# Value matmuls of the fourth key block, 256 columns wide in one bank, with an addition on VectorE

**Profile.** One profiled execution on the slowest core, in us unless ns is written; L12 is line 12 of the kernel. 1 busy time (PEld: TensorE's weight loads), 2 busy tenths in 40 slices (PEclk: granted clock), 3 DMA queues, 4 the chain that ended last, 5 costly groups with the idle time before them and its releaser, 6 DMA issues.

```text
span 638.2 us, 10798 instructions
## 1 busy us (share of the span) xinstructions
PE 629.7 (99%) x3719; PEld 545.7 (86%) x3719; DVE 478.6 (75%) x962; ACT 425.0 (67%) x821; POOL 366.0 (57%) x406
## 2 busy tenths in 40 slices
PE   8999999999999999999999999999999999999998
PEld 6888888978888888888888889989898999999996
DVE  7888888698888888888888885476764686744443
ACT  5998988798886766667879976454544455443432
POOL 6766766544440000000137768999988899978840
PEclk9999999999999999999999999999999999999999
DMA  6735343133331000000111122121214121222101
GB/s 152 179 75 120 83 99 92 34 100 99 100 100 33 1 1 1 1 1 33 34 50 50 50 67 83 34 67 34 66 34 133 34 67 34 67 100 66 34 0 67
DMA packets 81574, 39.50 MB, mean 62 GB/s; under 512 B 42864, under 2 KB 75888, under 8 KB 81520
## 3 DMA queue, kind: packets, MB, share of 16 engines
q1 hardware_dynamic: 79744, 38.29, 21.5%
q10 hardware_dynamic: 1776, 0.52, 0.3%
HBM read 35.13 MB, written 3.15 MB: 60 GB/s over the span
## 4 chain that ended last, share of the span: by engine, by line
PE 89%; DVE 4%; POOL 3%; issue 2%; ACT 2%; POOLq 0%; DVEq 0%; ACTq 0%
PE bank L622 29%; PE bank L623 28%; PE bank L624 28%; POOL probs L557 1%; PE bank L673 1%; DVE probs L1241 1%; PE bank L635 1%; POOL v_pad L572 1%; DVE PT L1226 1%; PE bank L674 1%; DVE qk_t L1207 1%; PE bank L720 0%; ACT probs L971 0%; ACT qk_t L938 0%; DVE den L1319 0%
## 5 line engine op out<-in xcount | busy, mean ns | idle before, releaser
L497 POOL TENSOR_TENSOR W<-wo_st,W 128x512 fp32r<-128x512 f32 x16 | 20.8, 1301 | 143.7 <-ACT W L1083 143.7
L622 PE MATMUL bank<-XS,WR 128*128 128x256 f32 x336 | 95.0, 283 | 0.0
L624 PE MATMUL bank<-XS,WR 128*128 128x256 f32 x336 | 95.0, 283 | 0.0
L623 PE MATMUL bank<-XS,WR 128*128 128x256 f32 x336 | 95.0, 283 | 0.0
L622 PE MATMUL bank<-G,W 128*128 128x512 f32 x192 | 74.9, 390 | 0.8 <-DVE G L1311 0.8
L622 PE MATMUL bank<-W,G 128*128 128x512 f32 (+1 forms) x193 | 75.4, 391 | 0.1
L623 PE MATMUL bank<-W,G 128*128 128x512 f32 (+1 forms) x193 | 75.3, 390 | 0.0
L622 PE MATMUL bank<-X,W 128*128 128x512 f32 x192 | 75.0, 390 | 0.0
L624 PE MATMUL bank<-W,G 128*128 128x512 f32 (+1 forms) x193 | 74.9, 388 | 0.0
L624 PE MATMUL bank<-X,W 128*128 128x512 f32 x192 | 74.8, 389 | 0.0
L623 PE MATMUL bank<-X,W 128*128 128x512 f32 x192 | 74.7, 389 | 0.0
(11 more groups left out here) (148 smaller groups left out, 1817.7 us busy)
## 6 DMA issues: line engine op xcount, KB each, us to landing
stage<-in_moe_w_in_dram SPq DMA_DIRECT2D x64, 256.0 KB, 2.8
stage<-in_moe_w_out_dram SPq DMA_DIRECT2D x16, 256.0 KB, 2.9
wo_st<-in_moe_w_out_dram SPq DMA_DIRECT2D x16, 256.0 KB, 2.6
q_nat<-in_q_dram SPq DMA_DIRECT2D x48, 64.0 KB, 2.2
v_nat<-in_v_dram SPq DMA_DIRECT2D x16, 192.0 KB, 3.1
k_nat<-in_k_dram SPq DMA_DIRECT2D x42, 64.0 KB, 2.2
out_dram<-out SPq DMA_DIRECT2D x5, 256.0 KB, 3.6
out_dram<-h SPq DMA_DIRECT2D x3, 256.0 KB, 3.2
```

The source lines that it names most:

```text
L497: g.tensor_tensor(W[:, 1, f, LO, :], wo_st[:, f % 2, :], W[:, 1, f, HI, :].bitcast(F32), ALU.subtract).then_inc(wo_lo, 1)
L622: pe.matmul(o, wh, mh, start=start, stop=False, skip_group_check=skip)
L623: pe.matmul(o, wh, ml, start=False, stop=False, skip_group_check=skip)
L624: return pe.matmul(o, wl, mh, start=False, stop=stop, skip_group_check=skip)
```

**Old kernel.**

- median of 3 runs: 640.37 us (640.0 to 642.55)
- the profiled execution's own time: 639.98 us
- its span: 638.2 us
- TensorE busy: 629.7 us (99%)
- VectorE busy: 478.6 us (75%)
- ScalarE busy: 425.0 us (67%)
- GpSimd busy: 366.0 us (57%)
- TensorE's granted clock: 1.00 in every stretch asked for (0 to 202 us)
- TensorE busy from 77 to 102 us, within attention: 24.88 of 25.00 us
- VectorE busy there: 21.82 of 25.00 us
- ScalarE busy there: 23.11 of 25.00 us

**Task.**

```python
scores = q @ k.T / sqrt(64)
keep = (key < 4) | (0 <= query - key < 128)
a = softmax(where(keep, scores, -1e9))
x = a @ v                       # then 1536 tokens x 512
h = x @ w_in
g = (a0 + a1*h + a2*h**2 + a3*h**3) / (1 + |b0|*|h| + |b1|*h**2 + 1e-6)
x = g @ w_out
h = x @ w_in2
out = (h * sigmoid(1.702*h)) @ w_out2
```

**Change tried.** In all units but the last, the values of key block 3 are made as six matmuls of 256 columns into the second bank, in which the query blocks 4 and 5 move up by 128 columns. Query block 3 then has two parts, one in each bank. In step 4 of the next unit VectorE copies the first bank's part to SBUF, and later adds the second bank's part to it and writes the sum back to the first bank, in front of the next keys' low parts. TensorE waits for that addition before the sinks' values, which accumulate on the sum. The last unit keeps its two cuts.

```diff
+        q3 = place("q3", [P, P])
...
+        def o_cols(c0, n):
+
+            at = c0 % N + (P if c0 >= N else 0)
+            return O_bank[c0 // N][:, at:at + n]
...
                     pe.wait_ge(sk_lo, u + 1)
+                    if u < UNITS - 1:
+                        pe.wait_ge(q3_added, u + 1)
                     for j in range(2):
                         last = sink_values(u, j)
...
-                cuts = [(first_q, n_q)] if first_q // N == (first_q + n_q - 1) // N else [(first_q, P), (first_q + P, P)]
-                for c0, cn in cuts:
+                across = first_q < N < first_q + n_q
+                if across and u < UNITS - 1:
+                    blocks = [(O_bank[1][:, 0:n_q], 0, n_q, True)]
+                elif across:
+                    blocks = [(o_cols(first_q, P), 0, P, False), (o_cols(N, P), P, P, True)]
+                else:
+                    blocks = [(o_cols(first_q, n_q), 0, n_q, kb == 0)]
+                for o, c0, cn, fresh in blocks:
                     for h in range(2):
-                        off = kb * 256 + (c0 - first_q)
-                        o = O_bank[c0 // N][:, c0 % N:c0 % N + cn]
+                        off = kb * 256 + c0
                         last = three(o, vh[:, kb, h, :], vl[:, kb, h, :], PT[:, HI, h, off:off + cn],
-                                     PT[:, LO, h, off:off + cn],
-                                     h == 0 and (kb == 0 or (c0 == N and c0 > first_q)), False, skip=True)
+                                     PT[:, LO, h, off:off + cn], h == 0 and fresh, False, skip=True)
                 last.then_inc(pv_done, 1)
...
+            def copy_third(u):
+                dve.wait_ge(pv_done, NQ * u + NQ // 2)
+                ve.tensor_copy(q3[:, :], o_cols(N - P, P)).then_inc(q3_copied, 1)
+
+            def add_third(u):
+
+                dve.wait_ge(pv_done, NQ * u + NQ // 2 + 1)
+                dve.wait_ge(q3_copied, u + 1)
+                ve.tensor_tensor(o_cols(N - P, P), q3[:, :], O_bank[1][:, 0:P], ALU.add).then_inc(q3_added, 1)
...
                     gs = NQ * u + n
+                    if n == NQ - 2 and u:
+                        copy_third(u - 1)
                     row_minima(u, n)
...
                     if gs:
                         scale_of(*divmod(gs - 1, NQ))
+                    if n == NQ - 2 and u:
+                        add_third(u - 1)
                     if n == QK_AT[2] + 1 and u:
                         qk_low(u, 2)
```

More of the change, by code:

```diff
@@ L233, in attention_and_two_mlps @@
         o_ready = sem("o_ready")
+        q3_copied = sem("q3_copied")
+        q3_added = sem("q3_added")
         cases_zero = sem("cases_zero")
@@ L680, in sink_values @@
                 c0 = (j + 2) * P
-                return pe.matmul(O_bank[c0 // N][:, c0 % N:c0 % N + P], v_ex[:, j, u, :], psk[:, :],
+                return pe.matmul(o_cols(c0, P), v_ex[:, j, u, :], psk[:, :],
                                  start=False, stop=True, skip_group_check=True)
@@ L960, in x_high @@
                 x = X[:, token_blocks(c0, c1), HI, u % PAIRS, u // PAIRS, :]
-                sc.activation(x, O_bank[c0 // N][:, c0 % N:c0 % N + (c1 - c0)].rearrange("p (t c) -> p t c", c=HALF),
+                sc.activation(x, o_cols(c0, c1 - c0).rearrange("p (t c) -> p t c", c=HALF),
                               ACT.Copy).then_inc(x_hi, 1)
@@ L1260, in x_low @@
                 hi, lo = (X[:, token_blocks(c0, c1), j, u % PAIRS, u // PAIRS, :] for j in (HI, LO))
-                ve.tensor_tensor(lo, O_bank[c0 // N][:, c0 % N:c0 % N + (c1 - c0)].rearrange("p (t c) -> p t c", c=HALF),
+                ve.tensor_tensor(lo, o_cols(c0, c1 - c0).rearrange("p (t c) -> p t c", c=HALF),
                                  hi.bitcast(F32), ALU.subtract).then_inc(x_lo, 1)
+            def copy_third(u):
[5 more added lines that the diff above has]
+                ve.tensor_tensor(o_cols(N - P, P), q3[:, :], O_bank[1][:, 0:P], ALU.add).then_inc(q3_added, 1)
             def pick_cases():
```

**Forecast.** The prediction took TensorE to bound the kernel in attention, with VectorE's added work fitting its slack. From 640.4 us it took off 4.6 and added 0.9 for GpSimd, giving 636.7 us, range 635.6 to 639.3.

**After the run.** About level: a run takes 0.4% less time than it did.

The changed kernel takes 637.78 us (median of 6 runs, 637.47 to 638.11) against 640.32 us before (median of 6, 640.0 to 642.55); the ratio is 0.996, 95% interval 0.9948 to 0.9971. It is faster by 2.5 us, 0.4%. The profiled execution has a span of 636.0 us against 638.2, TensorE busy 626.3 us against 629.7 and VectorE 481.6 against 478.6; the granted clock is 1.00 in both.

A forecast was written before the change was run, and what follows sets the result against it.

The forecast's parts named there:

- the case that had got 0.28: The whole kernel's time stays within 0.5% of the time before; chance 0.28.
- First term: Attention, key block 3's values: six matmuls of 256 columns remove 0.67 us of TensorE a unit, about 4.6 us in all.
- Second term: Two attention units where TensorE already waits for GpSimd cannot both give their 0.67 us; 0.9 us charged, an estimate.
- The rival: Attention: VectorE's additions push keys, minima and exponentials back until TensorE waits 0.9 us a unit, 642 us; slower had 0.07.

**Why the prediction was right in direction and range, and too high in the gain.**

**Outcome.** Predicted were 636.7 us (635.6 to 639.3), with 0.65 for a gain over 0.5%. Measured were 637.78 us against 640.32, a gain of 2.5 us or 0.4% where 3.7 us were forecast; it was the case that had got 0.28. The range, 3.7 us wide, was as wide as the gain that was forecast, so that it held says little; the account below does.

**The mechanism was right.** The prediction had TensorE bound attention and its added VectorE work fall into VectorE's idle time. TensorE does bound it, and making the fourth key block's values as six matmuls of 256 columns in place of twelve of 128 shortens its path. With TensorE's part of the change alone the kernel took 637.28 us against 640.00, so that part is the gain.

**First term, mis-sized: 0.67 us a unit; it is 0.57 to 0.58.** A unit is one pass over two heads, and seven of the eight are changed. (Seven times 0.67 is 4.7; the prediction's sum has 4.6.) The prediction took six matmuls of 256 columns as 0.79 us, from a group followed by transposes. Here the scores follow. Within the group the matmuls start every 0.12 us, but the first scores matmul starts 0.21 us after the last of them (82.44 to 82.65), where a transpose starts 0.12 us after. The group takes 0.89 us; seven units save 4.0 us and not 4.6. That is about half of the 1.2 us between 3.7 and 2.5.

**Second term, too small: 0.9 us given back; it is about 1.65.** The prediction charged 0.9 us for GpSimd alone. Counted in seven periods, from the transpose of one unit's sink probabilities to that of the next, attention went from 93.53 to 91.14 us, 2.39 us of the 4.0 to 4.1. The rest is the main cause of the small gain: TensorE gets earlier to operands that had come in just ahead of it or that it waited for already, and none of them comes earlier for the change. By place:

- 0.77 us in the two units with weight work. TensorE's wait for GpSimd's scaled probabilities there grew from 0.44 to 1.04 us, by all of the saving; the units still gained 0.19 and 0.20 us, because another wait of 0.2 us behind it went away. With the weight work out of attention in both kernels, these two units gained 0.42 and 0.48 us: 0.51 us of the 0.77 hang on it. The prediction had seen this wait and charged 0.9 us for it, which was a little too much.
- 0.55 us in the first unit, which the prediction did not see. Its sinks' values wait for a transfer that is made once. It landed 0.6 us before they started in the kernel before, and makes TensorE wait 0.3 us in the changed one. With the transfer put ahead of a reload (and the weight work out) this unit gained 0.44 us in place of 0.03. That run did both, but the weight work does not lie in this unit, and with GpSimd's part of it moved by a unit and the transfer left where it was the unit again gained 0.03 us. Of the other 0.25 us, 0.12 come from VectorE: its small operation on the sums of the exponentials (L1263, 128x2) took 0.43 us there in place of 0.16, until an instruction of GpSimd had ended.
- 0.35 us in the ordinary units, 0.09 to 0.13 each. VectorE's row minima begin late after the addition, ScalarE's exponentials and high parts follow late, and the output's low part, for which the next unit's values wait, ends 0.1 us too late. Without VectorE's copy and addition two of these units gained 0.56 us in place of 0.45. In the first unit and the two with weight work the same 0.10 to 0.16 us is still missing once their own waits are gone.

**VectorE was slack, but not quite.** The prediction let the added work cost nothing while three score banks stand between the minima and the scores. For the scores this held, and the same work in the kernel before cost nothing: 640.13 us against 640.00. Overlooked was the second way by which VectorE holds TensorE, the low part of the finished output. It costs 0.23 us in all, the difference of the seven periods with and without VectorE's part. The rival, VectorE as the limit and 642 us, did not come true.

**GpSimd's work cannot be shifted for free.** With its weight work one unit later the two units fell to 13.28 us in the kernel before, and the next ones rose from 13.24 to 13.97 and 14.00; the time stayed at 639.87 us. There TensorE waited 0.70 us for VectorE's low part of the probabilities, and VectorE was late because its operation on the sums, 0.16 us elsewhere, took 1.11 us and ended 0.02 us after GpSimd's. The prediction had VectorE and GpSimd as two separate accounts; the trace shows that they are not. No run takes this coupling away alone, so its share of the 1.65 us stays open. Nor was a kernel run with the weight work out, the transfer early and VectorE's part absent at once, so that the full 0.58 us comes back in every unit is not shown.

On the size of the saving the Trainium skill helps. The page "TensorE: Matmul & The Clock Gate", section "LDWEIGHTS (loading the stationary operand)", gives a weight load in ns as its columns divided by 1.2, whatever the rows; for 128 columns that is an estimate of 107 ns. The spacing in the trace agrees with it: matmuls with a weight load each start every 0.11 us at 128 moving columns and every 0.12 us at 256, so half as many take 0.89 us in place of 1.46. The records of these weight loads last longer, 0.19 us each, and overlap.

**What to carry to other kernels.**

A saving on the bounding engine is worth its local size only up to the next wait that stands just behind it: list, for each unit, how early every operand of the shortened stretch is, one-off transfers and the low-precision parts on other engines included, before multiplying by the number of units. Measure a group of short matmuls up to the instruction that really follows it. Compare two kernels by periods between one recurring instruction: here 0.1 us a unit could be told apart, where the total times of the kernel before ran from 639.8 to 642.6 us. And where two engines seem to have room each, look whether an instruction of the one gets longer while the other works.

**What the runs showed of the hardware.**

VectorE's operation on two sums per partition in SBUF, `st<-st` 128x2 (L1249, in the changed kernel L1263), took 0.16 to 0.17 us from 27 to 115 us in both kernels where no instruction of GpSimd was under way when it began. Where one was, it ended after that instruction in all but one case, and took up to 0.93 us, with the weight work a unit later up to 1.11. An example from the kernel before:

```profile
45.87 1.00 POOL L572 TENSOR_TENSOR v_pad<-v_nat,v_pad 128x384 fp32r<-128x384 f32 x1
...
46.01 0.88 DVE L1249 TENSOR_SCALAR st<-st 128x2 f32<-128x2 f32 x1
```

It ended at 46.89 us, 0.02 us after GpSimd's instruction (46.87). In the changed kernel one of 0.93 us ended at 49.63, 0.03 us after GpSimd's work on the weights (49.60). In the same stretches VectorE's operations that read a bank kept their durations, 0.68 us for 128x512. Why the two engines meet here no run shows.

TensorE's clock fell after the stall that the weight work caused when it was put behind attention. The kernel before with that edit; TensorE waited 4.7 us up to 116.21 us:

```profile
110.00:116.00 6.00, 1.48 (x14) 1.33 (x12) 2.67 (x10) 3.95 (x9) 5.77 (x10) 0.87 0.01 1
116.00:118.00 2.00, 1.79 (x4) 1.49 (x5) 0.00 (x0) 0.00 (x0) 2.00 (x3) 0.50 0.34 91
118.00:120.00 2.00, 2.00 (x9) 1.75 (x7) 0.00 (x0) 0.00 (x0) 0.53 (x1) 0.50 0.56 195
120.00:122.00 2.00, 2.00 (x14) 2.00 (x14) 0.09 (x1) 0.60 (x1) 0.00 (x0) 0.69 0.70 238
```

The granted clock stood at 0.50, the level of 1.2 GHz, from 116 to 120 us, and was back at 1.00 from 122 us on. Matmuls of 256 columns with a weight load each start every 0.21 us there, against 0.12 at a clock of 1.00. So the stall cost more than its own length; in the kernels with the weight work inside attention, where its longest wait from 20 to 120 us is 1.1 us, the clock stays at 1.00.
